# Local and global attention ahead of two expert layers: the order of loads and steps in attention, and which queues issue them

**Trace summary.** One profiled execution on the slowest core, in us unless ns is written; L12 is line 12 of the kernel. 1 busy time (PEld: TensorE's weight loads), 2 busy tenths in 40 slices (PEclk: granted clock), 3 DMA queues, 4 the chain that ended last, 5 costly groups with the idle time before them and its releaser, 6 DMA issues.

```text
span 865.7 us, 17132 instructions
## 1 busy us (share of the span) xinstructions
PE 795.3 (92%) x4939; PEld 654.3 (76%) x4940; DVE 434.2 (50%) x1141; ACT 409.8 (47%) x944; POOL 76.0 (9%) x154
## 2 busy tenths in 40 slices
PE   5878888864999999999998999999999999999995
PEld 4656565543788888887887888888899988888994
DVE  2466656668526466358428654434344433343441
ACT  5678887760226256347426544433343343334342
POOL 6000000000111111110110000000010010001001
PEclk9999999985999999999999999999999999999998
DMA  8677776791116277278617311001010100001000
GB/s 204 138 173 183 163 182 145 238 322 55 37 36 209 74 238 230 66 256 263 203 38 233 118 26 35 27 1 36 13 50 12 38 36 0 17 31 48 0 24 36
DMA packets 112336, 91.67 MB, mean 106 GB/s; under 512 B 79088, under 2 KB 83184, under 8 KB 112304
## 3 DMA queue, kind: packets, MB, share of 16 engines
q1 hardware_dynamic: 106832, 73.97, 30.1%
q0 software_dynamic: 5040, 16.52, 5.5%
q10 hardware_dynamic: 432, 0.79, 0.3%
HBM read 76.04 MB, written 15.20 MB: 105 GB/s over the span
## 4 chain that ended last, share of the span: by engine, by line
PE 77%; SPq 6%; ACT 5%; DVE 4%; issue 3%; DMA 3%; ACTq 0%; POOL 0%; DVEq 0%; POOLq 0%
PE ps L1444 22%; PE ps L1434 21%; PE ps L1370 13%; PE ps L1391 11%; DMA stage_a<-in_moe_w 2%; PE ps L1380 2%; SPq L380 2%; ACT scores L636 1%; ACT weights_hi L646 1%; PE ps L1155 1%; SPq L349 1%; SPq L378 1%; PE ps L1413 1%; SPq L376 1%; PE ps L1352 1%
## 5 line engine op out<-in xcount | busy, mean ns | idle before, releaser
L778 ACT ACTIVATE h_relu<-ps 128x384 f32<-128x384 f32 (+1 forms) x80 | 42.7, 534 | 165.0 <-DVE h_min L1129 165.0
L1434 PE MATMUL ps<-x2T_hi,weights_hi 128*128 128x384 f32 (+1 forms) x320 | 114.7, 358 | 0.1
L1434 PE MATMUL ps<-x2T_lo,weights_hi 128*128 128x384 f32 (+1 forms) x320 | 114.3, 357 | 0.0
L1434 PE MATMUL ps<-x2T_hi,weights_lo 128*128 128x384 f32 (+1 forms) x320 | 114.2, 357 | 0.0
L1444 PE MATMUL ps<-weights_hi,elu_hi 128*128 128x512 f32 x272 | 108.4, 399 | 0.6 <-DVE weights_lo L870 0.6
L1444 PE MATMUL ps<-weights_hi,elu_lo 128*128 128x512 f32 x272 | 107.2, 394 | 0.0
L1444 PE MATMUL ps<-weights_lo,elu_hi 128*128 128x512 f32 x272 | 107.0, 393 | 0.0
L1133 DVE SCALAR_TENSOR_TENSOR h_relu<-h_min,h_relu 128x384 f32<-128x384 f32 (+1 forms) x80 | 49.0, 612 | 91.1 <-ACT h_min L779 91.1
L1129 DVE TENSOR_SCALAR h_min<-ps 128x384 f32<-128x384 f32 (+1 forms) x80 | 48.7, 609 | 73.2 <-PE ps L1434 73.2
L1136 DVE TENSOR_TENSOR elu_lo<-h_relu,elu_hi 128x384 fp32r<-128x384 f32 (+1 forms) x80 | 49.0, 612 | 50.7 <-ACT elu_hi L781 50.7
L870 DVE TENSOR_TENSOR weights_lo<-stage_a,weights_hi 128x512 f32 (+1 forms) x80 | 51.2, 688 | 41.9 <-ACT weights_hi L646 40.8
(11 more groups left out here) (232 smaller groups left out, 1388.4 us busy)
## 6 DMA issues: line engine op xcount, KB each, us to landing
stage_a<-in_moe_w SPq DMA_DIRECT2D x64, 256.0 KB, 3.5
stage_b<-in_moe_w SPq DMA_DIRECT2D x48, 256.0 KB, 5.0
v_windows<-in_v_l SPq DMA_DIRECT2D x30, 256.0 KB, 3.7
y_sorted<-y_row POOLq DMA_DIRECT2D x20, 256.0 KB, 2.4
q_rows<-in_q_l SPq DMA_DIRECT2D x32, 128.0 KB, 2.6
k_rows<-in_k_l SPq DMA_DIRECT2D x32, 128.0 KB, 2.7
v_rows<-in_v_l SPq DMA_DIRECT2D x16, 256.0 KB, 2.9
x_rows<-x_tiles SPq DMA_DIRECT2D x4, 1024.0 KB, 8.6
```

The lines of the kernel that those rows point to most:

```text
L778: act.activation(rl[:, f % 2, 0:w], bank(U_B[f % 2], w), ACT.Relu).then_inc(s_rl, 1)
L1434: a = pe.matmul(bank(U_B[f % 2], w), wt[:, k * F2 + f * P:k * F2 + (f + 1) * P], x[:, k, 0:w], start=(k == 0 and x is x2h[z] and wt is wh) ...
```

**Old kernel.**

| | us |
|---|---|
| time, median of 3 | 868.49 |
| the profiled execution's own time | 867.22 |
| its span in the profile | 865.7 |
| TensorE (PE) busy in the span | 795.3 |
| VectorE (DVE) busy | 434.2 |
| ScalarE (ACT) busy | 409.8 |
| GpSimd (POOL) busy | 76.0 |
| mean DMA rate, GB/s | 106 |

**Computes.**

```python
k_all = np.concatenate([k_g, k_l], axis=2)
v_all = np.concatenate([v_g, v_l], axis=2)
s_g = scale * np.matmul(q_g, k_all.transpose(0, 1, 3, 2))
out_g = np.matmul(sm(s_g), v_all)                 # global queries see every key
s_ll = scale * np.matmul(q_l, k_l.transpose(0, 1, 3, 2))
mask = np.abs(pos[:, None] - pos[None, :]) <= 32
s_ll = np.where(mask, s_ll, -1000000000.0)        # local queries see a band
s_lg = scale * np.matmul(q_l, k_g.transpose(0, 1, 3, 2))   # and the global keys
a_l = sm(np.concatenate([s_lg, s_ll], axis=-1))
out_l = np.matmul(a_l, np.concatenate([v_g, v_l], axis=2))
return np.concatenate([out_g, out_l], axis=2)
```

**Modification.**

- The rows of q and k and the raw weights are loaded ahead of the values in each duo. For the first duo, k rows of the first pair and all rows of the second are issued from ScalarE's queue, the rest from SyncE's.
- The tiles `v_rows` and `vg_rows` are gone. Global queries take their values from `VW`, the windows that local steps use: four tiles of 128, 128, 128 and 64 keys and one of 96, where the first 32 rows of the first window now hold the global values. They use four column groups of 32 queries, one for each head, and 64 values in width instead of 128.
- The five small loads of global values of each pair are issued by GpSimd.
- `attn_T` of the next duo's pairs stands at the steps 2 and 4 instead of one at step 0 (second pair of the same duo) and one at step 3; ScalarE's weight split stands at the steps 1 and 3 instead of 2 and 4.
- The output of the global queries is scaled in one VectorE operation instead of four, into a tile ordered by head; SyncE's DMAs place it in the last tile of `X`, where ScalarE copied before.
- The zeroing of `kT`, `qgT` and `zeros` is spread over GpSimd and VectorE.

```diff
-    V_DMAS = 8
+    V_DMAS = 4
+    VG_DMAS = 5
...
+        G_KEYS = [(0, P), (P, P), (2 * P, P), (3 * P, P // 2), (3 * P + P // 2, P - SG)]
...
+        def load_rows(engine, row, src, i, z):
+            for h in range(2):
+                engine.dma_start(row[:, z, :, h, :],
+                                 src[bass.ds(2 * i + h, 1), :, :].rearrange("o (j p) d -> p (o j) d", p=P)
+                                 ).then_inc(s_qk[z], 16)
...
             def load_v(j, z, first=False, last=False):
...
                 if not first:
                     sp.wait_ge(s_O, STEPS * j if z else STEPS * j - 2)
-                sp.dma_start(vrow[:, z, :, :, :].rearrange("p h j d -> p h (j d)"), v_p[:, two, :]).then_inc(s_v[z], 16)
...
+                sp.dma_start(VW[SG:P, z, 0, :, 0, :],
+                             v_n[two, 0:P - WINDOW, :].rearrange("h s d -> s h d")).then_inc(s_v[z], 16)
+                for h in range(2):
+                    sp.dma_start(VW[:, z, 0, h, 1:QT, :],
+                                 v_n[bass.ds(2 * i + h, 1), P - WINDOW:SL - WINDOW, :].rearrange(
+                                     "o (m p) d -> p (o m) d", p=P)).then_inc(s_v[z], 16)
...
-                sp.dma_start(vgr[:, z, :, :], vg_p[:, two, :]).then_inc(s_v[z], 16)
-                for n in range(QT):
-                    sp.dma_start(VG[n * SG:(n + 1) * SG, z, n, :],
-                                 vg_p[:, bass.ds(2 * i + n % 2, 1), :].rearrange("s o d -> s (o d)")
-                                 ).then_inc(s_v[z], 16)
...
-            for z in range(2):
-                load_qk(z, z, first=True)
-            sp.wait_ge(s_vz, 2)
-            for z in range(2):
-                load_v(0, z, first=True)
+            load_rows(sp, qrow, q_n, 0, 0)
+            load_global_rows(sp, qgr, qg_p, 0, 0)
+            load_v(0, 0, first=True)
+            for z in range(2):
                 first_job_piece(z, z, w1[0, 0:P, z * PC:(z + 1) * PC], first=True)
                 load_qk(z + 2, z)
+            load_v(0, 1, first=True)
...
             with sp.Fori(1, HALF // 2) as j:
                 for z in range(2):
+                    first_job_piece(2 * j + z, z, w1[0, bass.ds(j * P, P), z * PC:(z + 1) * PC])
                     load_qk(2 * j + (z + 2), z)
+                for z in range(2):
                     load_v(j, z)
-                    first_job_piece(2 * j + z, z, w1[0, bass.ds(j * P, P), z * PC:(z + 1) * PC])
...
+            def place_global(b):
+                sp.wait_ge(s_X, B_STEPS * (b + 1) - 2)
+                columns = X[SG * b:SG * b + SG, TT - 1, :].rearrange("p (j g d) -> p j g d", j=2, d=D)
+                for g in range(4):
+                    sp.dma_start(columns[:, :, g, :], XS[g * SG:(g + 1) * SG, 2 * b:2 * b + 2, :]).then_inc(s_xg, 16)
...
         @block.gpsimd
...
+            def load_vg(j, z, first=False):
+                i = 2 * j + z
+                two = bass.ds(2 * i, 2)
+                if not first:
+                    pool.wait_ge(s_O, STEPS * j if z else STEPS * j - 2)
+                pool.dma_start(VW[0:SG, z, 0, :, 0, :], vg_p[:, two, :]).then_inc(s_vg[z], 16)
+                for n in range(QT):
+                    pool.dma_start(VG[n * SG:(n + 1) * SG, z, n, :],
+                                   vg_p[:, bass.ds(2 * i + n % 2, 1), :].rearrange("s o d -> s (o d)")
+                                   ).then_inc(s_vg[z], 16)
...
                 for r in (0, 1, 3, 4):
                     pack_px(j, r)
+                    if r < 2:
+                        load_vg(j, r)
...
         @block.scalar
...
-                    if r % 3 == 0 and not (last and r == 3):
-                        attn_T(2 * j + (1 + r // 3), 1 - r // 3)
-                    if r == 2 or r == 4:
-                        z = r // 2 - 1
+                    if first and r == 0:
+                        attn_T(1, 1)
+                    if (r == 2 or r == 4) and not last:
+                        attn_T(2 * j + (r // 2 + 1), r // 2 - 1)
+                    if r == 1 or r == 3:
+                        z = r // 2
                         act.wait_ge(s_raw0[z], 16 * j + 16)
                         split_hi(bass.ds((2 * j + z) * PC, PC), z)
...
         @block.tensor
...
-                    for t in range(QT):
-                        for z in range(2):
-                            pe.matmul(bank(O_B)[z * 2 * SG:(z + 1) * 2 * SG, 0:2 * D],
-                                      PTG[:, t * P + z * 2 * SG:t * P + (z + 1) * 2 * SG], vrow[:, z, :, t, :],
-                                      start=(t == 0), stop=False)
-                    for z in range(2):
-                        m = pe.matmul(bank(O_B)[z * 2 * SG:(z + 1) * 2 * SG, 0:2 * D],
-                                      PGG[:, z * 2 * SG:(z + 1) * 2 * SG], vgr[:, z, :, :], start=False, stop=True)
+                    for t, (at, n_keys) in enumerate(G_KEYS):
+                        for g in range(4):
+                            z, h = divmod(g, 2)
+                            probs = PTG[0:n_keys, t * P:(t + 1) * P] if t < QT else PGG[:, :]
+                            u, w = (0, t) if t < QT else (1, QT - 1)
+                            m = pe.matmul(bank(O_B)[g * SG:(g + 1) * SG, 0:D], probs[:, g * SG:(g + 1) * SG],
+                                          VW[0:n_keys, z, u, h, w, :], start=(t == 0), stop=(t == QT))
                 m.then_inc(s_O, 1)
 
             def duo(j, first=False, last=False):
 
                 for r in range(STEPS):
                     attn_S(j, r)
-                    if r % 3 == 0 and not (last and r == 3):
-                        attn_T(2 * j + (1 + r // 3), 1 - r // 3)
+                    if first and r == 0:
+                        attn_T(1, 1)
+                    if (r == 2 or r == 4) and not (first or last):
+                        attn_T(2 * j + (r // 2 + 1), r // 2 - 1)
                     if not (first and r < 2):
                         attn_P(*earlier(j, r, 2))
+                    if (r == 2 or r == 4) and first:
+                        attn_T(2 * j + (r // 2 + 1), r // 2 - 1)
                     if not (first and r < 3):
                         attn_O(*earlier(j, r, 3))
```

More of the change, by code:

```diff
@@ L110, in local_global_attention_moe_elu @@
     assert qk_end == base + 2 * JW * 4
-    vrow, at = place(at, "v_rows", [P, 2, 2, QT, D], F32)
     VW, at = place(at, "v_windows", [P, 2, 2, 2, QT, D], F32)
     VG, at = place(at, "v_global_blocks", [P, 2, QT, D], F32)
-    vgr, at = place(at, "vg_rows", [SG, 2, 2, D], F32)
     mask, at = place(at, "mask", [P, QT, KEYS], F32)
@@ L130, in local_global_attention_moe_elu @@
     PG, at = place(at, "probsT_global_keys", [P, 2, P], F32)
-    PGG, at = place(at, "probsT_global_global", [SG, P], F32)
+    PGG, at = place(at, "probsT_global_last", [P - SG, P], F32)
     kT, at = place(at, "kT", [P, 2, JT, KEYS], F32)
@@ L136, in local_global_attention_moe_elu @@
     raw1, _ = place(base + 3 * JW * 4, "expert1_raw", [P, JW], F32)
-    XG, at = place(hT_at, "x_global", [SG, B, DM], F32)
+    XS, at = place(hT_at, "x_global_by_head", [P, DUOS, D], F32)
     assert at <= small_at
@@ L243, in local_global_attention_moe_elu @@
     k_n = k_l.rearrange("b h s d -> (b h) s d")
-    v_p = v_l.rearrange("b h (p j) d -> p (b h) (j d)", j=QT)
     v_n = v_l.rearrange("b h s d -> (b h) s d")
@@ L279, in local_global_attention_moe_elu @@
         s_v = [sem(f"v_in{z}") for z in range(2)]
-        s_ve = sem("v_edges_in")
+        s_vg = [sem(f"v_global_in{z}") for z in range(2)]
+        s_ve, s_zeros = sem("v_edges_in"), sem("zeros_ready")
         s_T, s_Tc = sem("qk_transposed"), sem("qkT_copied")
@@ L313, in local_global_attention_moe_elu @@
         GLOBAL = 2
+        G_KEYS = [(0, P), (P, P), (2 * P, P), (3 * P, P // 2), (3 * P + P // 2, P - SG)]
+        assert G_KEYS[QT][0] + G_KEYS[QT][1] == GK
         def earlier(j, r, k):
@@ L337, in chunks_of_last_layer, with load_global_rows @@
                 chunk(2 * j + 2, 0, 3, 7 * j + 7, (3 * j + 3, 2 * j + 2, 2 * j + 2))
+        def load_rows(engine, row, src, i, z):
[3 more added lines that the diff above has]
+                                 ).then_inc(s_qk[z], 16)
+        def load_global_rows(engine, row, src, i, z):
+            engine.dma_start(row[:, z, :, :], src[:, bass.ds(2 * i, 2), :]).then_inc(s_qk[z], 16)
         @block.sync
@@ L343, in load_qk @@
             def load_qk(i, z, first=False):
-                two = bass.ds(2 * i, 2)
                 if not first:
                     sp.wait_ge(s_T, 3 * (i - 1))
[L347 to L353, removed]
+                load_rows(sp, qrow, q_n, i, z)
+                load_rows(sp, krow, k_n, i, z)
+                load_global_rows(sp, qgr, qg_p, i, z)
+                load_global_rows(sp, kgr, kg_p, i, z)
             v_rows = v_n.rearrange("h s d -> (h s) d")
@@ new lines, in load_v @@
+                for h in range(2):
+                    sp.dma_start(VW[:, z, 0, h, 1:QT, :],
```

(87 more changed lines are left out.)

**Effect.** Change in run time: -2.7%.

The kernel after took 846.20 us (median of 4, 843.36 to 848.45) against 868.59 us in the same comparison; the ratio is 0.973, interval 0.9704 to 0.9756.

What follows compares the result with a forecast made beforehand. The prediction took SyncE's queue to bound attention's rounds, with ScalarE next. Gains of 14.5 us in eight rounds, 4 at the start and 2 at the end sum to 20.5 us, giving 848 us, range 840 to 858.

Steps and rivals of the forecast that it cites:

- The limit of a round: Attention rounds of 18.83 us: SyncE's queue, issuing 30 loads a round, was read as the limit.
- 12.4 us a round for the relieved queue: SyncE in attention: removed or moved issues save 6.4 us a round, so it needs about 12.4 us and stops limiting.
- The transposes: Attention: q/k transposes move one or two steps ahead of their use, so their ScalarE copies leave the path; no separate size.
- The next limit: Attention rounds after the change: ScalarE limits next, with 15.7 us of work in an expected round of 17.0 us.
- the term of the rounds: Eight attention rounds: each falls to 17.0 us, 1.8 us gained each, 14.5 us in all.
- The start: Start of attention: fourth pair's last row load, issued at 27.29 us, comes ten microseconds earlier, worth about 4 us.
- The end: End of attention: one VectorE scaling instead of four and earlier weights give about 2 us.
- The other side: Attention: GpSimd's small loads cost 2.2 us each, rounds last 22 us, time 894 us; chance of slower 0.03.

Runs made afterwards that it cites:

- order alone: Kernel before with transposes at steps 2 and 4, splits at 1 and 3, raw weights and rows ahead of values, all loads on SyncE: 859.01 us, ratio 0.9893.

**Why the prediction was right on the time, and where its steps were off.**

The main cause of the 22.4 us: the old kernel's rounds (a round is two head pairs in five steps) had two limits of nearly the same length, and the change removed both. One was SyncE's queue: with all 30 to 32 loads of a round on it, and the new step order, six rounds averaged 18.5 to 19.0 us. The other was a loop of ScalarE, VectorE and TensorE through the weight split: ScalarE made the high half of a weight piece late in a step, VectorE stood before the low half and so came late to the next maximum, ScalarE waited for that maximum with its exponentials and transposed copies, and TensorE for the copies. With the old step order a round lasted 18.57 us even with ten loads moved off SyncE's queue. With both gone a round lasts 15.9 us.

**The limit of a round.** The prediction named SyncE's queue. That was half of it. With the ten small loads of a round alone moved to GpSimd the kernel before gained only 2.9 us of 868.7. With them alone put back on SyncE the new kernel took 858.2 us, so 12.0 of the 22.4 us hang on them once the other limit is gone. Parts do not add up here: small loads alone 2.9 us, order alone 9.7 us. The prediction's 12.4 us a round for the relieved queue counted only the loads taken away and passed over four that the change adds, as the windows of the values now take four loads a pair and not two; the queue was measured at 11.7 us a round all the same.

The Trainium skill, DMA: Bandwidth & Descriptors, section "Issuing engines are not separate DMA queues", says that DMAs started by different engines share the same 16 DMA engines and that starting them from several only saves the sequencer's time to initiate them, "which is usually small relative to the DMA itself". No run here takes the sharing apart; what the runs show is that bandwidth did not set the round: the kernel before with its small loads on GpSimd moved 185 GB/s, the new kernel with transposes and splits at their old steps 147 GB/s, and both had a round of 18.57 us. For a single load the second part agrees with the rows: about 0.6 us of the queue beside a median of 2.1 to 3.7 us from issue to landing. But loads overlap and the issues of one queue do not: with all loads on SyncE and the new order, 32 issues at 0.58 us made 18.5 us, longer than any engine's work in a round, and that was not small. The Trainium skill, Perfetto Trace Analysis, section "What \"DMA-bound\" means", counts an issuing engine whose track is solid DMA slices among the ways to be DMA-bound. By it the kernel before, whose SyncE waited 3.6 us in 100, was bound there; the 2.9 us gained by easing that queue alone show that this was only one of its two limits.

**The transposes.** The prediction had the copies of q and k leave ScalarE's path because the transposes move ahead of their use. Moving them was worth little by itself: with the transposes alone at their old steps the new kernel took 852.3 us, 6.1 us more. The prediction passed over the move of the weight split from steps 2 and 4 to steps 1 and 3. That is the step that failed: it put this move at nothing. With the splits alone put back the new kernel took 896.1 us, as VectorE stood 20.2 us in 80 before the low half. That figure is the price of the old place together with the new place of the transposes, and a granted clock of 0.85 is in it; with the transposes at their old steps too, the place of the split was worth 1.5 us a round (18.57 against 17.10 us) and 9.8 us of the time (862.0 against 852.3 us). The row was in the trace before: VectorE waited 26.4 us, 13 times, for ScalarE's `weights_hi`. An engine busy 66% looked as if it had slack, but what comes next in its program order, the maximum, is on the path.

**The next limit.** The prediction took ScalarE for it, at 15.7 us of work a round. It was busy 15.2 us a round in a round of 15.9 us. The prediction left 1.3 us of slack, for a round of 17.0 us; 0.7 us was left. So the term of the rounds was mis-sized: 14.5 us was forecast for eight rounds at 1.8 us each, and between the second and the eighth global score step alone, six rounds, the profile shows 17.2 us (116.1 us became 99.0), or 2.9 us each.

**The start.** Forecast 4 us, from rows that are issued sooner on two queues. The fourth pair's last row load was issued at 16.84 us instead of 27.29, as forecast, and its transposes no longer waited. But the first score matmul came 0.5 us later (at 9.92 us, where it was 9.41), as TensorE's wait for the first pair's rows, the k rows now issued by ScalarE, ended at 6.17 us instead of 5.65. By the second global score step 3.3 us were gained. TensorE then lost 2.0 us to values that are now issued behind rows:

```profile
16.84 0.43 SPq L349 DMA_DIRECT2D kg_rows<-in_k_g  x1
...
41.91 0.68 PE L1260 MATMUL ps<-v_global_blocks,probsT_global_keys 128*128 128x256 f32 x2 [1.97 <-DMA v_windows<-in_v_l]
```

**The end.** Forecast 2 us, for one scaling instead of four and earlier weights; measured about 0.8 us lost. Up to the eighth global score step 20.5 us were gained, at the end of the span 19.7. One VectorE scaling of 0.28 us did replace four of 1.15 us together, and the last weights were issued at 132.73 us instead of 161.36. But GpSimd issues the last pair's small loads at 137.6 to 140.1 us, behind a packing copy and the loads of the pair before, and the last of them took 5.09 us to land, where 2.7 us is the median; TensorE stood 1.9 us for it:

```profile
137.59 0.54 POOL L522 DMA_DIRECT2D v_windows<-in_v_g  x1
138.12 1.96 POOL L524 DMA_DIRECT2D v_global_blocks<-in_v_g  x4
...
144.77 1.22 PE L1276 MATMUL ps<-v_windows,probsT_global 128*32 128x64 f32 x32 [1.94 <-DMA v_global_blocks<-in_v_g]
```

It landed beside a 1 MB store of `x_rows` issued at 138.69 us; that the store delayed it was not tested.

So 17.2 + 3.3 - 0.8 = 19.7 us between the two profiled executions (22.4 us between the medians), where 14.5 + 4 + 2 = 20.5 us was forecast. The total was near because a term too small and two too large cancelled. That is luck. So is the size of the rounds' gain: it needed the move of the split, for which the forecast had no term, as with the queue alone relieved a round still took 18.57 us.

**The other side.** The prediction's way to a loss was that GpSimd would be slow, at 2.2 us for each small load. An issue took it 0.52 us (four in 2.09 us), 5.3 us a round beside packing copies, and SyncE's relief outweighed it. Two waits of TensorE go through GpSimd: 1.95 us at 20.6 us, for a packing copy that stood behind the issues of four stores of zeros to `y_sorted` (18.01 to 20.20 us), and the one near the end told above.

**What to carry to other kernels.**

Before an engine's queue or chain of waits is named as the limit of a loop, ask how long the loop would be without it: here two limits of a round lay about half a microsecond apart, each hid the other, easing one was worth 3 to 10 us, and the change that removed both 22 us. In software-pipelined code on in-order engines, look at what stands directly ahead of the handoff on the path: off-path work that waits for another engine (the low half behind the high half) delays everything behind it. Moving it by one step took 1.5 us off a round of 18.57 us, and leaving it in place while other work of the same engine moved ahead of it into its step made the kernel 34 us slower (862.0 to 896.1 us). Count issues per round for each queue as well as bytes.

**What the runs showed of the hardware.**

- SyncE's queue needed 0.58 to 0.63 us for each load of a full round, with the gaps between them, and size did not decide it: four loads of 8 KB took 1.82 us of its queue, one of 256 KB 0.36 to 0.39 us, and one of 16 KB (`vg_rows`) 1.00 us. GpSimd needed 0.52 us for each small load.
- In the new kernel with its splits alone put back, where TensorE was left idle more (busy 61.03 of 80 us against 76.36 of 80 in the new kernel), the granted clock of the stretch was 0.85 instead of 1.00, a mix of its two levels of 1.2 and 2.4 GHz. The same 16 score matmuls took 0.77 us at 98.53 us of that run, with the clock at 1.00, and 1.34 us at 104.26 us, right behind a wait of 3.30 us, with the clock at 0.50.
